# Turning the hidden rows of 29 expert tiles by transposing DMAs in place of TensorE, in a fused attention, MoE and FFN kernel

### What does this kernel compute?

```python
N, D, E, F = (1536, 512, 8, 1024)
...
    logits = x @ w_gate
    noise_scale = np.log1p(np.exp(x @ w_noise))
    noisy_logits = logits + noise_scale * noise
    top2 = np.argpartition(-noisy_logits, 2, axis=1)[:, :2]
...
    for e in range(E):
        for k in range(2):
            mask = top2[:, k] == e
            if not mask.any():
                continue
            h = np.maximum(x[mask] @ w1[e], 0.0)
            out[mask] += top2_w[mask, k, None] * (h @ w2[e])
```

### What was edited?

For tiles 1 to 29 the float32 result of the first product is copied out of PSUM as two planes of 16-bit words (the upper and the lower halves of each float), one half by ScalarE and one by VectorE. One transposing DMA on SyncE's queue turns both planes (128 x 2048 words, 512 KB). VectorE joins the turned planes to floats in h_row, and ReLU is applied when hT_hi and hT_lo are made from it. Tiles 0 and 30 are still turned by TensorE. TensorE's order in tile t is now: first product of t, turn x of t+1, second product of t-2. The wait of a first product for its PSUM banks is now for the two halves, which in turn wait until the transposing DMA before has landed. GpSimd gathers tile 26 before the weights of expert 3 and not behind them. Some semaphores of the routing are merged.

```diff
@@ SyncE
+            def turn_halves(t):
+                sp.wait_ge(first_halved, t)
+                sp.wait_ge(second_halved, t)
+                if t >= 2:
+                    sp.wait_ge(h_joined, t - 1)
+                sp.dma_start_transpose(hT_halves[:].rearrange("p a (c m) -> p (a c) m", m=P), h_halves[:].rearrange("p a f -> p (a f)")).then_inc(halves_turned, 16)
...
-            for t in range(FIRST + RING, 2 * NT):
+            for t in range(FIRST + RING, STORED_FIRST):
+                store_tile(t)
+            turn_halves(1)
+            for t in range(STORED_FIRST, STORED_SECOND):
+                store_tile(t)
+            turn_halves(2)
+            for t in range(STORED_SECOND, 2 * NT):
                 store_tile(t)
             for t in range(FIRST + ROWS, TILES):
+                if t - FIRST > 2:
+                    turn_halves(t - FIRST)
                 if t >= 2 * NT:
                     store_tile(t)
                 sp.wait_ge(x_turned, t - ROWS + 1)
                 load_row(t)
+            for t in range(TILES - FIRST, TILES - 1):
+                turn_halves(t)
@@ ScalarE
+            def halve_first(t):
+                act.wait_ge(h_done, t + 2)
+                if is_later(t, 2):
+                    act.wait_ge(halves_turned, 16 * (t - 1))
+                nc.scalar.copy(h_halves[:, :, 0:BANK], bank_halves[:, :, 0:BANK]).then_inc(first_halved, 1)
+            def hT_of_row(t, to):
+                act.wait_ge(h_joined, t)
+                nc.scalar.activation(to[:].rearrange("p c m -> p (c m)"), h_row[:], ACT.Relu).then_inc(hT_hi_ready, 1)
...
+            def tile(t):
+                halve_first(t)
+                xT_out(t + 1)
+                act.wait_ge(tiles_done, t)
+                hT_of_row(t - 1, hT_hi)
+                store_row(t - 2)
@@ VectorE
+            def halve_second(t):
+                dve.wait_ge(h_done, t + 2)
+                if is_later(t, 2):
+                    dve.wait_ge(halves_turned, 16 * (t - 1))
+                nc.vector.tensor_copy(h_halves[:, :, BANK:F], bank_halves[:, :, BANK:F]).then_inc(second_halved, 1)
+            def join(t):
+                dve.wait_ge(halves_turned, 16 * t)
+                if is_later(t, 2):
+                    dve.wait_ge(hT_lo_ready, t)
+                nc.vector.tensor_copy(row_halves, hT_halves[:]).then_inc(h_joined, 1)
...
+            def tile(t, first=False):
+                halve_second(t)
+                xT_out(t + 1)
+                y_out(t - 2, first)
+                hT_of_row(t - 1, hT_lo, hT_hi)
+                join(t)
@@ TensorE
-            def tile(t, age, half=0, uses=0):
-                older = weights_of(t - 2) if age >= 2 else None
-                loads, w = weights_of(t)
...
-                turn_x(t, half, uses)
...
-                    second_of(t - 2, older, age == 2)
...
-                    turn_h().then_inc(h_turned, 1)
...
-                    first_product(w).then_inc(h_done, 1)
+            def first_of(t, weights):
+                loads, w = weights
                 pe.wait_ge(w1_ready, loads)
+                pe.wait_ge(xT_lo_ready, t + 1)
+                if is_later(t, 2):
+                    pe.wait_ge(first_halved, t - 1)
+                    pe.wait_ge(second_halved, t - 1)
+                first_product(w).then_inc(h_done, 1)
+            def tile(t, half, uses):
+                older, newer = weights_of(t - 2), weights_of(t)
+                first_of(t, newer)
+                turn_x(t + 1, half, uses)
+                second_of(t - 2, older)
```

More of the change, by code:

```diff
@@ L22 @@
 F32, F32R = mybir.dt.float32, mybir.dt.float32r
-I32, U32, F16 = mybir.dt.int32, mybir.dt.uint32, mybir.dt.float16
+I32, U32, F16, U16 = mybir.dt.int32, mybir.dt.uint32, mybir.dt.float16, mybir.dt.uint16
 ALU, ACT, AX = mybir.AluOpType, mybir.ActivationFunctionType, mybir.AxisListType
@@ L63 @@
 ROWS = 2
+STORED_FIRST, STORED_SECOND = 12, 20
 GM = TPB * 2 * E
@@ L176, in build @@
             x_first = sb("x_first", [P, FIRST, DM], where=room)
+            last_h_row = x_first[:, 0:F // DM, :].rearrange("p r d -> p (r d)")
             xT_hi = sb("xT_hi", [P, KD, P], F32R, where=room)
@@ L183, in build @@
             last_hT_lo = sb("last_hT_lo", [P, KF, P], F32R, where=room)
-            sb("under_f_hT", [P, KF * P], where=room)
+            h_halves = sb("h_halves", [P, 2, F], U16, where=room)
             y_row = sb("y_row", [P, DM], where=room)
+            hT_halves = sb("hT_halves", [P, 2, KF * P], U16, where=room)
         with ExitStack() as room:
@@ L202, in build @@
         consts_done = sem("consts_done")
-        pool_step = sem("pool_step"); pool_waited = sem("pool_waited"); pe_waited = sem("pe_waited")
+        pool_step = sem("pool_step"); pool_waited = sem("pool_waited")
         small_loaded = sem("small_loaded"); noise_loaded = sem("noise_loaded")
@@ L216, in build @@
         gate_multiplied = sem("gate_multiplied"); logits_added = sem("logits_added"); logits_turned = sem("logits_turned"); logits_copied = sem("logits_copied")
-        neg_abs_done = sem("neg_abs_done"); exp_done = sem("exp_done"); exp1_done = sem("exp1_done"); ln_done = sem("ln_done")
-        gap_done = sem("gap_done"); ratio_done = sem("ratio_done")
+        argument_ready = sem("argument_ready"); function_done = sem("function_done")
+        NEG_ABS, EXP1, GAP = 1, 2, 3
+        EXP, LN, RATIO = 1, 2, 3
         picks_done = sem("picks_done"); ranks_done = sem("ranks_done"); counts_done = sem("counts_done")
@@ L228, in build @@
         h_done = sem("h_done"); h_ready = sem("h_ready"); h_turned = sem("h_turned")
+        first_halved = sem("first_halved"); second_halved = sem("second_halved"); halves_turned = sem("halves_turned"); h_joined = sem("h_joined")
         hT_hi_ready = sem("hT_hi_ready"); hT_lo_ready = sem("hT_lo_ready")
@@ L262, in build @@
         last_y_bank = p67[:, DM:2 * DM]
+        bank_halves = h_bank[:].bitcast(U16).rearrange("p (f half) -> p half f", half=2)
+        row_halves = h_row[:].bitcast(U16).rearrange("p (f half) -> p half f", half=2)
         f_h_bank = [p01[:, GT * i:GT * (i + 1)] for i in range(2)]
@@ L623, in _ @@
             load_weights(lambda c: weight_piece(2, c), 2, 0)
-            gather_tiles(2 * NT, 2 * NT + 2)
+            gather_tiles(2 * NT, 2 * NT + 3)
             load_weights(lambda c: weight_piece(3, c), 3, 1)
-            gather_tiles(2 * NT + 2, TILES)
+            gather_tiles(2 * NT + 3, TILES)
             with pool.Fori(2, E // 2) as j:
@@ L772, in _ @@
             second_hi_out(3)
[L773 to L776, removed]
+            act.wait_ge(argument_ready, NEG_ABS)
+            nc.scalar.activation(r_sc[:, 2, :], r_sc[:, 1, :], ACT.Exp).then_inc(function_done, 1)
+            act.wait_ge(argument_ready, EXP1)
+            nc.scalar.activation(r_sc[:, 4, :], r_sc[:, 3, :], ACT.Ln).then_inc(function_done, 1)
             second_lo_out(0)
@@ L788, in _, with xT_out, h_out, hT_of_bank @@
             second_lo_out(4)
-            act.wait_ge(gap_done, 1)
-            nc.scalar.activation(t_sc[:, 1, 0:NT], t_sc[:, 0, 0:NT], ACT.Exp).then_inc(ratio_done, 1)
+            act.wait_ge(argument_ready, GAP)
+            nc.scalar.activation(t_sc[:, 1, 0:NT], t_sc[:, 0, 0:NT], ACT.Exp).then_inc(function_done, 1)
             second_lo_out(5)
[L794 to L797, removed]
+            def xT_out(t):
                 act.wait_ge(x_turned, t + 1)
                 nc.scalar.copy(xT_hi[:].rearrange("p c m -> p (c m)"), xT_bank).then_inc(xT_hi_ready, 1)
-                if not first:
-                    act.wait_ge(h_turned, t)
-                    nc.scalar.copy(hT_hi[:].rearrange("p c m -> p (c m)"), hT_bank[:]).then_inc(hT_hi_ready, 1)
+            def h_out(t, to):
+                act.wait_ge(h_done, t + 2)
+                nc.scalar.activation(to, h_bank[:], ACT.Relu).then_inc(h_ready, 1)
+            def hT_of_bank(turned_before):
+                act.wait_ge(h_turned, turned_before + 1)
+                nc.scalar.copy(hT_hi[:].rearrange("p c m -> p (c m)"), hT_bank[:]).then_inc(hT_hi_ready, 1)
+            def halve_first(t):
+                act.wait_ge(h_done, t + 2)
+                if is_later(t, 2):
[4 more added lines that the diff above has]
+                nc.scalar.activation(to[:].rearrange("p c m -> p (c m)"), h_row[:], ACT.Relu).then_inc(hT_hi_ready, 1)
             def store_row(t):
@@ L807, in store_row @@
                 act.dma_start(ys_dram[bass.ds(t * P, P), :], y_row[:]).then_inc(y_stored, 16)
-            tile(0, True)
-            for t in range(1, FIRST):
+            def tile(t):
[4 more added lines that the diff above has]
+                store_row(t - 2)
+            xT_out(0)
+            h_out(0, h_row[:])
+            xT_out(1)
+            hT_of_bank(0)
+            halve_first(1)
+            xT_out(2)
+            act.wait_ge(spare_filled, 16)
+            tile(2)
+            with act.Fori(FIRST, TILES - 1) as t:
                 tile(t)
```

(103 more changed lines are left out.)

### What does the profiler show before the change?

How to read it: one execution, slowest core, us unless ns; L and a number is a source line. 1 busy time by engine, 2 the same in 40 slices (tenths; PEclk the granted TensorE clock), 3 DMA queues, 4 the chain that set the end, 5 groups by cost and what they waited for, 6 DMA issues and landing times.

```text
span 778.9 us, 13252 instructions
## 1 busy us (share of the span) xinstructions
PE 758.4 (97%) x4507; PEld 621.6 (80%) x4508; DVE 254.3 (33%) x601; ACT 228.3 (29%) x384; POOL 368.2 (47%) x313
## 2 busy tenths in 40 slices
PE   7989999999999999999999999999999999999998
PEld 6767767778888888888888888888888888888886
DVE  2766572121221212222122221165443334332223
ACT  4667762211212122221212212144222222221221
POOL 5376827458788687878388852810110001000000
PEclk9898999999999999999999999999999999999999
DMA  9898665994443725353454622261010101010001
GB/s 179 182 212 209 214 216 151 322 340 146 148 173 98 228 95 202 94 207 103 175 162 135 203 66 57 92 230 54 28 55 27 55 2 53 0 54 0 0 1 54
DMA packets 77042, 97.75 MB, mean 125 GB/s; under 512 B 45768, under 2 KB 49008, under 8 KB 76976
## 3 DMA queue, kind: packets, MB, share of 16 engines
q1 hardware_dynamic: 58832, 45.52, 20.9%
q0 software_dynamic: 12464, 43.79, 17.6%
q10 hardware_dynamic: 5712, 7.99, 2.8%
HBM read 75.43 MB, written 23.59 MB: 127 GB/s over the span
## 4 chain that ended last, share of the span: by engine, by line
PE 85%; DMA 7%; POOL 2%; DVE 2%; issue 1%; SPq 1%; ACT 1%; ACTq 0%; POOLq 0%; DVEq 0%
PE p L1435 38%; PE p L1540 6%; PE p L1542 6%; PE p L1541 6%; PE p L1555 5%; PE p L1557 5%; PE p L1556 5%; PE p L1427 3%; DMA v_win<-in_v 3%; DMA x_ring<-x_tokens,token_of 2%; PE p L1422 2%; PE p L1243 1%; POOL x_ring L609 1%; DMA x_row<-x_by_tile 1%; DMA x_by_tile<-x_ring 1%
## 5 line engine op out<-in xcount | busy, mean ns | idle before, releaser
L566 POOL TENSOR_TENSOR w_lo<-stage,w_hi 128x1024 fp32r<-128x1024 f32 x56 | 134.0, 2393 | 4.7
L1435 PE MATMUL p<-w_hi,hT_hi 128*128 x240 | 96.5, 402 | 0.0
L1435 PE MATMUL p<-w_hi,xT_hi 128*128 x240 | 96.0, 400 | 0.3 <-DVE xT_lo L1076 0.3
L1435 PE MATMUL p<-w_lo,hT_hi 128*128 x240 | 93.9, 391 | 0.0
L655 POOL DMA_INDIRECT y_pick<-y_by_tile,slots x20 | 19.1, 957 | 157.5 <-PE p L1527 132.4
L1435 PE MATMUL p<-w_lo,xT_hi 128*128 x240 | 93.6, 390 | 0.0
L1435 PE MATMUL p<-w_hi,xT_lo 128*128 x240 | 93.5, 390 | 0.0
L1435 PE MATMUL p<-w_hi,hT_lo 128*128 x240 | 93.5, 390 | 0.0
L1540 PE MATMUL p<-f_xT_hi,w_hi 128*128 (+2 forms) x200 | 77.2, 386 | 0.8 <-DVE f_xT_lo L1120 0.8
L1541 PE MATMUL p<-f_xT_lo,w_hi 128*128 (+2 forms) x200 | 76.2, 381 | 0.0
L1542 PE MATMUL p<-f_xT_hi,w_lo 128*128 (+2 forms) x200 | 76.2, 381 | 0.0
(11 more groups left out here) (231 smaller groups left out, 1290.5 us busy)
## 6 DMA issues: line engine op xcount, KB each, us to landing
stage<-in_moe_w POOLq DMA_DIRECT2D x48, 512.0 KB, 4.3
w_land<-in_moe_w SPq DMA_DIRECT2D x16, 512.0 KB, 5.2
y_by_tile<-y_row ACTq DMA_DIRECT2D x29, 256.0 KB, 2.0
x_by_tile<-x_ring SPq DMA_DIRECT2D x28, 256.0 KB, 5.6
x_row<-x_by_tile SPq DMA_DIRECT2D x28, 256.0 KB, 3.1
v_win<-in_v SPq DMA_DIRECT2D x8, 384.0 KB, 5.3
x_tokens<-x_out SPq DMA_DIRECT2D x12, 256.0 KB, 6.5
out<-f_y SPq DMA_DIRECT2D x9, 256.0 KB, 2.0
```

Source lines behind the costliest of these rows:

```text
L566: pool.tensor_tensor(w_lo[:, par, cols], stage[:, c % STAGES, :], w_hi[:, par, cols].bitcast(F32), ALU.subtract).then_inc(lo_split, 1)
L1435: last = nc.tensor.matmul(bank, a, w, start=(c == 0 and i == 0), stop=(c == left_hi.shape[1] - 1 and i == 2))
```

### What were the times without the change?

| what | before |
|---|---|
| time, median of 3 runs | 779.41 us (778.78 to 780.22) |
| time of the profiled execution | 780.53 us |
| its span | 778.9 us |
| mean granted TensorE clock | 0.989 of full |
| PE busy | 758.4 us (97%) |
| PE weight load busy | 621.6 us (80%) |
| VectorE busy | 254.3 us (33%) |
| ScalarE busy | 228.3 us (29%) |
| GpSimd busy | 368.2 us (47%) |
| PE's share of the chain that ended last | 85% |

### Did it help?

Slower: a run takes 1.7% more time than it did.

| what | before | after |
|---|---|---|
| time, median | 779.1 us (4 runs, 777.08 to 780.22) | 797.32 us (4 runs, 788.33 to 803.82) |
| ratio of comparable runs | 1 | 1.017 (95% interval 1.0136 to 1.0204) |
| the profiled execution, its span | 780.53 us, 778.9 us | 792.62 us, 791.0 us |
| mean granted TensorE clock | 0.989 | 0.978 |
| PE busy | 758.4 us | 742.0 us |

The kernel is slower by 1.7%; this ratio goes by the runs of 788.33 and 792.62 us and leaves out the two longest, which the median holds and in which the granted clock was lower (0.970 and 0.974 against 0.984 and 0.978). TensorE is busy 16 us less, and yet the expert tiles take 9.2 us longer and what follows them 6.5 us longer. (The start of the tiles, 3.6 us earlier, lies ahead of the change.)

What follows compares the result with a forecast made beforehand. The prediction took TensorE to bound the expert tiles. From 779.4 us it subtracted 17 us saved after tile 5 and added 4 us for queued transposing DMAs, giving 766 us, with a range of 752 to 800 us.

Steps and rivals of the forecast that it cites:

- What the change takes off TensorE: Expert tiles: turning h, 0.87 us in each of 29 tiles, leaves TensorE, at most 25 us; a tile of 12.2 becomes 11.4 us.
- That the transfer fits into a tile: Behind the crowded stretch: copying out, transfer and joining fit into 11.4 us if the transposing transfer lasts at most 7.7 us.
- What a late transfer does to others: SyncE's queue: transposing DMAs of tiles 1 and 2 stand ahead of the load of tile 5's rows, costing 4 us more.
- The rival, 10 us for each transfer and 825 us: Expert tiles: slower transposing transfers make a tile 13.7 us, the kernel about 825 us; chance of slower by over 0.2%: 0.34.
- The start of the tiles: Up to turning tile 5's x: savings lost waiting for its rows at 175.9 us; 4 us added for two queued transfers.
- The stretch behind it: After tile 5's x: 26 tiles save 0.87 us each, 22.6 us, less a product of 5.46 us left behind: 17 us.

### Why was the prediction wrong?

The forecast was 766 us, faster by 13 us; the kernel became slower by 1.7%, with a median of 797.3 us. The main cause is the transposing transfers: beside other transfers they landed late, up to 16.8 us after their issue, held first products (x by w1 of a tile) of TensorE for 15.3 us in all, and delayed the weights of the experts. With plain transfers of the same bytes in their place the kernel took 778.3 us, 1.003 times the kernel before on the same chips, and with transposing transfers of a sixteenth of the words 775.2 us, 0.998 times. The second cause, not foreseen, is the FFN's start: with the small transfers and eight operations of GpSimd less there it took 768.7 us, 0.990 times.

- **What the change takes off TensorE** was right. A tile was to shrink from 12.2 to 11.4 us by the 0.87 us of turning its hidden rows, and most tiles of the steady stretch do take 11.4 to 11.7 us.
- **That the transfer fits into a tile**: this step failed. Copying out, transfer and joining run one after another, which left 7.7 us for the transfer; a plain one took 4.3 us, so a transposing one was expected to fit. The median, 4.8 us, does, and the join took 2.15 us in the mean where 2.1 us were estimated. But the step compared a median with a limit that single transfers break: seven of 29 took longer than 7.7 us. The first took 16.8 us and one at 449 us took 13.5 us. Waits of TensorE of 10.8, 2.6, 0.6 and 1.2 us followed four of the seven; three, of 8.0 to 11.5 us, cost no wait, so a single miss has some slack. Nor was it the crowded start alone: with the transfers of tiles 1 to 5 made small the kernel still took 792.6 us, with a landing of 22.5 us and a wait of 10.2 us beside the next burst of weights.
- **What a late transfer does to others** was put at nothing but 4 us of queue. The first transposing DMA took 7.0 us to be issued, and the stores of gathered rows stood behind it; GpSimd issued the next weights at 165.5 us, where the kernel before did at 160.1 us (1.3 us of this is a gather that the change puts ahead of them). A load of weights landed in 5.9 us in the median in place of 4.3 us. The chain that ended last runs from there over GpSimd to TensorE's wait for weights at 298 us.
- **The rival, 10 us for each transfer and 825 us**, had the right object with the wrong form: no steady longer tile, but a few collisions and longer transfers around them.
- **The start of the tiles**: up to the turning of tile 5's x, whose rows come late, no gain was expected, and 4 us were added for two transfers in the queue. From the first turn of x to that of tile 5 the kernel before took 54.4 us, so 58.4 us were forecast; it took 64.9 us (117.94 to 182.81 us), and 52.9 us with all transfers small. The 4 us should have been 10.5 us.
- **The stretch behind it**, where 17 us were to be saved, saved 1.3 us: 331.0 us before, 329.7 us after, from tile 5's x to the end of the tiles. The largest single wait there, 4.9 us at 298 us, is for weights of an expert, whose loading and splitting came late. Behind that wait, from 297 to 306 us, the granted clock is 0.73 of full, part of it at 1.2 GHz in place of 2.4, and the first product takes 7.6 instead of 5.5 us. With small transfers the stretch saved 9.3 us. A wait of 3.6 us for weights remained even so, and its tile took 18.1 us in place of 11.4 us: that is 6.7 of the 7.7 us still missing. So with 11.4 us for a tile the weights are the next limit, and the prediction had no term for them.
- **The end of the tiles** was missing from the sum. With each second product now behind a first one, the last rows are stored later against the tiles' end, and GpSimd's gathers and combinations then end last: 6.5 us in the changed kernel, 10.0 us with small transfers, 0.1 us with eight operations less.
- VectorE's joins (putting the turned halves together) slow GpSimd's splits (making the low parts of the weights) from 2.39 to 3.22 us where they overlap; with a join of one eighth the kernel took 795.2 us, so this was not what made it slow. The Trainium skill, "SBUF — State Buffer", section "SBUF: two separate sides", has VectorE in some modes and GpSimd exclude each other at a shared port; the two means of the splits are in line with it.

What stays open: which of the other transfers, weights, gathers or rows, slows a transposing one; all late ones stood beside several of them, and no run took one kind away. Open is also how the loss divides between the first products that were held and the weights that came late.

### What carries over to other kernels?

Work moved from a busy engine to DMA is paid by its slow landings and not by its median, when its consumer stands in order ahead of work that the bound engine needs; look for the bursts that it will meet, and for what stands behind it in its queue. Price a transfer by the time that it takes of the engines in its form, not by its bytes. When a stage's order is moved by one step, follow its last result into the next stage: a chain with slack there, here GpSimd's 24 us, can become the one that ends last.

### What did the runs show of the hardware?

- A transposing transfer of 512 KB took more of the transfer engines than a plain one. Over the whole kernel the queue that carries it had 20.9% of the 16 engines in the 778.9 us before, 25.8% of 777.8 us with 29 plain transfers and 31.2% of 791.0 us with 29 transposing ones: by estimate 1.3 us and 2.9 us of all engines for each (the added time, divided by 29). Beside other transfers the total rate fell: 211 GB/s against 334 GB/s before at 140 to 158 us, 174 GB/s at 212 to 234 us with the first five small. The Trainium skill, "Advanced Engine Details and Errata", section "X-Bar Transpose (TRN2)", states that such DMAs are as fast as regular ones, with 350 to 400 GB/s to be expected; here the medians are 4.8 and 3.5 us and the slowest 16.8 and 9.6 us, and the measurement decides.
- The instruction that issues it took 1.6 us in the steady stretch and up to 7.1 us where the engines were full, and SyncE issued nothing else meanwhile; a plain one of the same size took 0.47 us in the median and 1.7 us at most.
